# Placing the experts' first tile with 0/1 marks and split rows, and a reordered end of attention

## The diff under test

The marks become plain 0/1 in fp32r. GpSimd splits the 9 tiles of x into an fp32r high part and the remainder, most of it during the last head; TensorE places the two parts with two fp32r products per tile in place of one fp32 product. The gate factors are placed by nine more fp32 products of one column, VectorE copies that column out, and ScalarE applies it while it copies the placed tile. VectorE works out the late gains behind the marks; the list of tiles waits for the gain column, and ScalarE's expert work now waits for the list and all scaled rows. ScalarE scales four late tiles behind the copy of the placed tile. At the end of attention, the last full value product is cut in two halves, the early logits are worked out and turned earlier, and several copies change their order.

```diff
@@ GpSimd
+            def split_x(tiles, cols, n):
...
+                pool.tensor_copy(high, src).then_inc(x_high, 1)
+                pool.wait_ge(x_high, n)
+                pool.tensor_tensor(low, src, high.bitcast(F32), ALU.subtract).then_inc(x_split, 1)
+
+            pool.wait_ge(pv_done, GH * (NH - 1))
+            pool.wait_ge(x_written, GH * (NH - 1))
+            for n, t in enumerate(range(EARLY, TPH)):
+                split_x(range(t, t + 1), slice(0, SETTLED), n + 1)
+            for t in range(EARLY):
+                pool.wait_ge(x_written, GH * (NH - 1) + t // 2 + 1)
+                split_x(range(t, t + 1), slice(0, D), LATE + t + 1)
+            pool.wait_ge(x_written, NIT * GB)
+            split_x(range(EARLY, TPH), slice(SETTLED, D), TPH + 1)
@@ TensorE, last tile of attention
+                    if last_tile:
+                        pv_begin(values[0], it - values[1])
+                        pv(values[0], values_bank(values[0]), 0)
+                        pe.wait_ge(logits_copied, 1)
+                        pe.transpose(score_banks[:, 4, 0:P], early_logitT[:, :], ident[:, :]).then_inc(logits_turned, 1)
...
-                    if final and s == SB - 2:
-                        pe.wait_ge(wg_landed, 32)
-                        pe.wait_ge(last_d_copied, 1)
-                        early_logits().then_inc(logits_done, 1)
+                    if last_tile:
+                        pe.wait_ge(x_written, NIT * GB - 2)
+                        turn_last_d(1)
+                        pv(values[0], values_bank(values[0]), 1)
@@ TensorE, placing
             def place_first(t):
 
                 pe.wait_ge(onehot_ready, t + 1)
-                return pe.matmul(first_fill, onehot[:, t, :], x_tok[:, t, :], start=(t == 0), stop=(t == TPH - 1))
+                pe.wait_ge(x_split, LATE + t + 1 if t < EARLY else TPH + 1)
+                parts = x_early_parts[t] if t < EARLY else x_late_parts[:, t - EARLY]
+                pe.matmul(first_fill, onehot[:, t, :], parts[:, 0, :], start=(t == 0), stop=False)
+                return pe.matmul(first_fill, onehot[:, t, :], parts[:, 1, :], start=False, stop=(t == TPH - 1))
+
+            def place_gains():
+
+                pe.wait_ge(gain_ready, 2)
+                for t in range(TPH):
+                    last = pe.matmul(gain_bank, onehot[:, t, :].bitcast(F32), gain[:, t:t + 1], start=(t == 0), stop=(t == TPH - 1))
+                last.then_inc(gains_placed, 1)
...
-            place_first(0)
             pe.wait_ge(logits_copied, 2)
...
                          ).then_inc(logits_turned, 1)
+            place_first(0)
             place_first(1)
             late_ranks()
             for t in range(2, TPH):
                 last = place_first(t)
             last.then_inc(first_placed, 1)
+            place_gains()
@@ ScalarE
-            act.wait_ge(gain_ready, 2)
-            for t in range(EARLY, TPH):
-                scale(t)
-
             act.wait_ge(first_placed, 1)
+            act.wait_ge(gain_row_ready, 1)
...
-                act.activation(placed[:, cols], first_fill[:, cols], ACT.Copy).then_inc(placed_copied, 1)
+                act.activation(placed[:, cols], first_fill[:, cols], ACT.Copy, scale=gain_row[:, 0:1]).then_inc(placed_copied, 1)
+            act.wait_ge(gain_ready, 2)
+            scale(EARLY)
...
             last.then_inc(xs_copied, 1)
+            for t in range(EARLY + 1, TPH):
+                scale(t)
...
+            act.wait_ge(lists_done, 1)
+            act.wait_ge(x_scaled, TPH)
             act.wait_ge(y1_copied, 1)
@@ VectorE, end of attention
                     pick(0)
+                    take_o(GB - 1, it)
                     invert_gain(0)
-                    for k in (GB - 2, GB - 1):
-                        take_o(k, it)
@@ VectorE, late batch
             pick(1)
-            invert_gain(1)
             place(1)
-            dve.wait_ge(gain_ready, 2)
             for t in range(EARLY, TPH):
                 mark(t)
+            invert_gain(1)
+            index(1)
...
+            dve.wait_ge(gains_placed, 1)
+            dve.tensor_copy(gain_row[:, :], gain_bank).then_inc(gain_row_ready, 1)
```

More of the change, by code:

```diff
@@ L64, in build @@
     AHEAD = 4
-    X_EARLY_IN = 9 * D * 4 + 512
+    X_EARLY_IN = 5 * D * 4
+    SETTLED = (NH - 1) * DH
     G_RING = 4
@@ L219, in build @@
         slot_f = small("slot_f", [TPH])
-        onehot = small("onehot", [TPH, P])
+        onehot = small("onehot", [TPH, P], F32R)
         over = small("over", [NE, NE])
@@ L237, in build @@
         sorted_part = small("sorted_part", [TPH])
+        gain_row = small("gain_row", [1])
         slot_idx = sb("slot_idx", [P, TPH], U32, top_at)
@@ L262, in build @@
         qT = sb("qT", [P, 2, 2, TPH * P], F32R)
+        late_parts_at = logitT_at + 3 * P * 4
+        x_late_parts = sb("x_late_parts", [P, TPH - EARLY, 2, D], F32R, late_parts_at)
+        v_at = logitT_at - 2 * KT * B * DH * 4
+        x_early_parts = [sb(f"x_early_parts{n}", [P, 2, D], F32R, at)
+                         for n, at in enumerate((v_at, q_turned_at, kT_at, kT_at + 2 * D * 4))]
+        assert late_parts_at + (TPH - EARLY) * 2 * D * 4 <= ring_at[3] + 512 and 2 * D <= KT * B * DH
         first_raw = sb("first_raw", [P, S + Q0 * P], F32, x_tok_at + (TPH - 4) * D * 4)
@@ L276, in build @@
         assert cursor[0] <= nc.sbuf_usable_end
-        assert kT_at <= ring_at[3] + X_EARLY_IN and ring_at[3] + (TPH - EARLY) * D * 4 <= kT_at
+        assert ring_at[3] + X_EARLY_IN + EARLY * D * 4 <= kT_at and ring_at[3] + (TPH - EARLY) * D * 4 <= ring_at[3] + X_EARLY_IN
         assert kT_at <= small_from and small_at[0] <= kT_end - TPH * P * 4
@@ L285, in build @@
         early_logit_bank, logit_bank = score_banks[:, 5, :], score_banks[:, 3, :]
+        last_unit_bank = score_banks[:, 3, :]
         batches = [range(0, EARLY), range(EARLY, TPH)]
@@ L292, in build @@
         first_fill = score_banks[:, 1, :]
+        gain_bank = score_banks[:, 0, 0:1]
         placed_bank = [spare_bank, turn[0]]
@@ L323, in build @@
         gain_ready = sem("gain_ready")
+        x_high = sem("x_high")
+        x_split = sem("x_split")
+        gains_placed = sem("gains_placed")
+        gain_row_ready = sem("gain_row_ready")
+        lists_done = sem("lists_done")
         x_scaled = sem("x_scaled")
@@ L849, in _ @@
                     pool_q_sum((n + 1) % 2, (n + 1) // 2 + (n + 1) % 2)
+            def split_x(tiles, cols, n):
+                late = tiles.start >= EARLY
+                src = x_tok[:, tiles.start:tiles.stop, cols]
+                if late:
+                    first = tiles.start - EARLY
+                    high, low = (x_late_parts[:, first:first + len(tiles), part, cols] for part in range(2))
+                else:
+                    src = x_tok[:, tiles.start, cols]
+                    high, low = (x_early_parts[tiles.start][:, part, cols] for part in range(2))
+                pool.tensor_copy(high, src).then_inc(x_high, 1)
[10 more added lines that the diff above has]
+            split_x(range(EARLY, TPH), slice(SETTLED, D), TPH + 1)
             pool.wait_ge(xs_zeroed, 16 * ZERO_PARTS)
@@ L947, in qk, with pv @@
                     last.then_inc(qk_done, 1)
-            def pv(k, bank):
+            def pv(k, bank, part=None):
                 tiles = groups[k][0]
@@ L955, in pv @@
                     todo = [(j, tiles[0], half, half * TAIL, TAIL) for j in range(KT) for half in range(B)]
+                if part is not None:
+                    todo = todo[part * KT:(part + 1) * KT]
                 for j, t, half, col, cols in todo:
@@ L961, in pv @@
                                      start=(j == 0), stop=(j == KT - 1))
-                last.then_inc(pv_done, 1)
+                if part != 0:
+                    last.then_inc(pv_done, 1)
             def pv_begin(k, it):
@@ L1001, in pe_body @@
                     bank, other = banks_of(s, first)
-                    in_turn = wide and not (first and s == 1)
+                    last_tile, last_but_one = final and s == SB - 1, final and s == SB - 2
+                    in_turn = wide and not (first and s == 1) and not last_tile
                     def score(order):
@@ L1024, in pe_body @@
                     pe.wait_ge(exp_done, g + 1)
-                    if unit and not in_turn and not begin:
+                    if last_tile:
+                        pe.wait_ge(prep_copied, units_done)
+                        turn_unit(last_unit_bank)
+                    elif unit and not in_turn and not begin:
                         turn_unit(unit_bank(s, first))
@@ L1049, in pe_body @@
                         turn_unit(bank)
-                    if values:
+                    if values and not last_tile:
                         pv_begin(values[0], it - values[1])
@@ L1057, in pe_body @@
                     else:
-                        pe.wait_ge(pt_copied_act, copied_act if wide else copied_act - 1)
```

(42 more changed lines are left out.)

## What the kernel has to compute

```python
# attention, B=2, 8 heads, 1152 keys, 576 pooled queries, 64 wide
q_pool = q.reshape(B, H, S // 2, 2, D).mean(axis=3)
scores = scale * np.matmul(q_pool, k.transpose(0, 1, 3, 2))
attn = np.exp(scores - scores.max(-1)); attn /= attn.sum(-1) + 1e-9
x = np.matmul(attn, v)                      # -> 1152 rows of 512
# top-1 of 8 experts, each row scaled by its gate
logits = x @ w_gate
e_idx = np.argmax(logits, axis=1)
gate_w = probs[np.arange(N), e_idx]         # softmax of the logits
eom = 1.0 / (1.0 + np.exp(-(x @ w_output_gate)))
for e in range(E):
    mask = e_idx == e
    h = np.maximum(x[mask] @ w1[e], 0.0)    # 512 -> 1024 -> 512
    out[mask] = gate_w[mask, None] * eom[mask, e, None] * (h @ w2[e])
# dense layer, 512 -> 2048 -> 512
h = x @ w_in
g = h * np.tanh(np.log1p(np.exp(h)))
out = g @ w_out
```

## Where the time went without the edit

| what | value |
|---|---|
| median of 3 runs | 671.48 us |
| profiled execution | 671.54 us, span 669.8 us, granted clock 0.998 |
| TensorE busy | 656.2 us, 98% of the span |
| VectorE, ScalarE, GpSimd busy | 483.5, 429.3, 92.2 us |
| first mark of the late batch begins (VectorE) | 279.29 us |
| placed tile is copied from 284.29, first expert product begins | 286.16 us |
| ScalarE's first ReLU of that tile begins | 288.39 us |
| transfer of the second tile's rows is issued | 288.40 us |
| these rows are first used by TensorE | 295.23 us |

### Its profile

The page is one execution under the profiler, slowest core; times in us unless marked ns, Lnnn a source line. Parts: engine busy times, 40 slices in busy tenths (PEclk is TensorE's granted clock), DMA queues, the critical chain, the costliest instruction groups (busy, mean ns, idle before and its releaser), DMA issues.

```text
span 669.8 us, 14826 instructions
## 1 busy us (share of the span) xinstructions
PE 656.2 (98%) x5135; PEld 589.2 (88%) x5135; DVE 483.5 (72%) x1140; ACT 429.3 (64%) x879; POOL 92.2 (14%) x136
## 2 busy tenths in 40 slices
PE   8999999999999999899999999999999999999996
PEld 7899999989999998389989999999998988899995
DVE  5666767667676674766666676677999998887873
ACT  6877778777777786556564666566766554545542
POOL 7704131322223000400000000000000000101001
PEclk9999999999999999999999999999999999999999
DMA  7799969897987403289971850043000000101001
GB/s 181 180 274 231 258 158 256 195 266 186 269 193 202 100 1 120 109 281 399 394 301 31 318 217 17 25 149 111 31 0 1 1 1 0 38 11 47 1 1 47
DMA packets 95352, 93.84 MB, mean 140 GB/s; under 512 B 41920, under 2 KB 70976, under 8 KB 94784
## 3 DMA queue, kind: packets, MB, share of 16 engines
q1 hardware_dynamic: 91536, 84.39, 43.3%
q10 hardware_dynamic: 2320, 4.00, 1.9%
q0 software_dynamic: 1440, 4.72, 1.8%
HBM read 59.80 MB, written 16.78 MB: 114 GB/s over the span
## 4 chain that ended last, share of the span: by engine, by line
PE 89%; DVE 5%; ACT 3%; issue 1%; DMA 1%; POOL 0%; ACTq 0%; DVEq 0%
PE score_banks L1247 14%; PE score_banks L959 11%; PE score_banks L1277 11%; PE turn L974 11%; PE score_banks L1262 10%; PE score_banks L1299 8%; PE score_banks L931 5%; PE score_banks L932 5%; PE turn L1299 4%; PE score_banks L937 2%; PE turn L881 1%; PE turn L1234 1%; PE turn L1225 1%; PE score_banks L1158 1%; DMA raw_k<-k 1%
## 5 line engine op out<-in xcount | busy, mean ns | idle before, releaser
L1353 ACT ACTIVATE probT<-turn 128x384 f32<-128x384 f32 (+2 forms) x184 | 88.4, 491 | 43.2 <-PE turn L974 38.8
L974 PE MATMUL turn<-ident,prob 128*128 128x128 f32 x648 | 101.7, 277 | 0.1
L1247 PEld LDWEIGHTS score_banks<-xsT,w_slot 128*128 128x128 f32 x832 | 94.6, 192 | 2.1 <-issue 1.3
L1247 PE MATMUL score_banks<-xsT,w_slot 128*128 x832 | 95.1, 275 | 0.7 <-ACT xsT L1492 0.7
L1347 ACT ACTIVATE prob<-score_banks,nmax 128x1152 f32<-128x1152 f32 x72 | 87.9, 1221 | 3.8 <-DVE nmax L1624 3.1
L974 PEld LDWEIGHTS turn<-ident,prob 128*128 128x128 f32 x648 | 76.8, 141 | 12.0 <-issue 5.5
L959 PE MATMUL score_banks<-probT,v_sb 128*64 128x128 f32 (+1 forms) x1440 | 80.1, 265 | 0.6 <-ACT probT L1353 0.6
L931 PE MATMUL score_banks<-kT,qT 128*128 128x384 f32 x192 | 78.2, 407 | 0.7 <-ACT prob L1347 0.6
L959 PEld LDWEIGHTS score_banks<-probT,v_sb 128*64 128x64 f32 x1440 | 71.3, 137 | 8.6 <-issue 6.0
L1614 DVE TENSOR_REDUCE nmax_part<-score_banks 128x1 f32<-128x768 f32 x72 | 68.7, 954 | 8.2 <-PE score_banks L932 3.0
L1853 DVE TENSOR_TENSOR w_lo<-w_slot,w_hi 128x512 fp32r<-128x512 f32 x104 | 69.2, 688 | 3.3 <-ACT w_hi L1518 3.2
(11 more groups left out here) (258 smaller groups left out, 1304.0 us busy)
## 6 DMA issues: line engine op xcount, KB each, us to landing
w_slot<-moe_w SPq DMA_DIRECT2D x16, 2048.0 KB, 16.9
slots_dram<-zeros SPq DMA_DIRECT2D x8, 1472.0 KB, 11.7
raw_k<-k SPq DMA_DIRECT2D x16, 288.0 KB, 6.8
v_sb<-v SPq DMA_DIRECT2D x16, 288.0 KB, 4.8
w_in_sb<-moe_w_in SPq DMA_DIRECT2D x2, 2048.0 KB, 7.7
w_out_sb<-moe_w_out SPq DMA_DIRECT2D x2, 2048.0 KB, 9.3
raw_q<-q SPq DMA_DIRECT2D x14, 256.0 KB, 3.7
qT<-q_hi SPq DMA_DIRECT2D x28, 128.0 KB, 2.5
```

The lines of the kernel that those rows point to most:

```text
L974: last = pe.transpose(bank[:, (j - begin) * P:(j - begin + 1) * P], prob[:, s % 2, j * P:(j + 1) * P], ident[:, :])
L1247: last = pe.matmul(h1_bank[f % 4][:, 0:P], w1_e[:, d, f * P:(f + 1) * P], xsT[:, d, bass.ds((t % XS_RING) * P, P)], start=(d == 0), stop=( ...
L1353: act.activation(probT[:, pt_of[s], begin * P:end * P], banks_of(s, first)[c % 2][:, 0:(end - begin) * P], ACT.Copy).then_inc(pt_copied_ac ...
```

## Timing with the edit

The edit hardly moved the run time (+0.23%).

The changed kernel takes 672.96 us, the median of 12 runs (672.25 to 674.47), against 671.47 us of the kernel before: ratio 1.0023, interval 1.0014 to 1.0031. It is slower by some 0.2%, where 669.4 us and a range up to 671.0 had been forecast. The profiled execution took 673.33 us with a span of 671.5 us and a mean granted clock of 0.992 (before: 671.54, 669.8, 0.998).

A forecast was written before the change was run, and what follows sets the result against it. The bound was the chain joining attention to the experts, where TensorE pauses for VectorE and ScalarE. Expert products about 3.7 us earlier, some given back, summed to 2.5 us less, shaded to 2.1: 669.4 us, range 668.0 to 671.0.

The forecast's parts named there:

- 1.65 us for the column: Behind placing: one-column passes 1.0 us, copy of the gain column 0.25, one scaling before the turned copy 0.4, all losses.
- a pause behind it: In the first expert products: TensorE runs four of eight output groups, then waits for ScalarE; a loss of 1.2 us.
- the new end of attention: End of attention: halved value product, VectorE choosing experts earlier, output turns no longer waiting 0.93 us; gain 1.8 us.
- the late logits turned before the first placement: Late batch: the 1.05 us first placement no longer precedes this turn; partly hidden by ScalarE's copy, so gain 0.6 us.
- Four VectorE steps off the way to the marks: Gate sum, two gain steps and slot index leave VectorE's path, near 0.20 us each; gain 0.75 us.
- The fp32r products: Placing behind the marks: ten fp32r products take 2.3 us where ten fp32 passes took 4.57; gain 2.25 us.
- The 18 one-column passes: Placing the gate factors on TensorE: at most 0.116 us each, estimated as a loss of 1.0 us in all.
- a scaling behind it: One scaling in front of the turned copy of the placed tile, a loss of 0.4 us.
- The forecast's own slower case: Passes cost 0.116 us each, list and late stores each pause 2 us, attention end gives 0.93: about 672.3 us; chance 0.07.
- the list's delay for ScalarE: The list of tiles, ended at 286.46 before, waits for the gain column and ScalarE for the list; pause 1.2 us.
- the same pause: TensorE's 1.2 us wait for ScalarE in the expert products, said to also cover the second tile's later-stored rows.

## Looking back

### Why the prediction was wrong

**The main cause.** The gate factors of the placed tile became a column of their own, and this gain column went into the path of all that follows: 18 passes of one column, a copy, and what waited behind the copy. Placing ended 4.85 us earlier than before (279.41, not 284.26), and the column's way took 3.37 us of this lead: 2.24 until the placed tile was copied, which now waited for the column, and 1.13 until it was turned, some 1.0 of them a wait for the experts' bounds (the tile at which each expert begins), which VectorE worked out behind the column. Slow TensorE work took 1.97 us, 0.39 in the turns and 1.58 in the expert products, with the granted clock at 0.50 until 288.4. The last 0.88 us, most of them a wait, went to the late rows of the second tile. Together that is 6.22 us, so these rows were turned 1.37 us later than before, and the time rose from 671.47 to 672.96 us.

The runs bear out the column's part. With the column and every wait for it left out, the list of tiles worked out without it, and two of the five late tiles scaled ahead of the placed tile's copy, the kernel took 669.18 us, against 672.96 us as the change has it. Of the 3.8 us between the two, 1.1 came back by order alone (the bounds and the starts of the list worked out in front of the column's copy, the late tiles scaled early: 671.85 us). Another 1.5, by the medians, came back when the gain products were given 128 columns in place of one (670.39 us, which lies between five runs near 669.7 and five near 671.1; in the profiled one, a short one, the clock stayed at 1.00). The last 1.2 us stand between that kernel and the one without the column, whose first expert product began 2.0 us earlier, but whose clock fell for some 3.4 us.

That 669.18 us is near the forecast of 669.4 is chance. The forecast had charged 1.65 us for the column and 1.2 us for a pause behind it; without these two its gains sum to 5.4 us, some 666.1 us. The kernel without the column was only 2.3 us faster than the one before: its turns again began 1.06 us after the bounds were copied, as in the changed kernel, and at the fallen clock its 64 first expert products took 9.03 us in place of 7.41.

**The first half of the sum came close.** The forecast gave 1.8 us for the new end of attention; the last turn of the output came 2.00 us earlier. It gave 0.6 for the late logits turned before the first placement; 0.25 came, as TensorE then waited 0.49 us for ScalarE's copy of the logits. Four VectorE steps off the way to the marks: 0.75 forecast, 0.57 measured. The fp32r products: 2.25 forecast, 2.03 measured, at 0.23 us each. Together 4.85 us at the end of placing, where 5.4 had been summed.

**The step that failed first: the gain column's price.** The 18 one-column passes were put at 1.0 us, as an estimate below the 0.116 us of an expert pass; they took 1.92 us on the chain, 0.107 each. Widening them to 128 columns raised the 2.06 us that they take in the timeline only to 2.17, so with one column or 128 a pass here cost nearly the same. With the copy the column cost 2.24 us, where 1.25 had been put for passes and copy; the 0.4 put for a scaling behind it did not show, as ScalarE did that scaling while TensorE waited for the bounds. The Trainium skill, in "TensorE: Matmul & The Clock Gate", section "LDWEIGHTS (loading the stationary operand)", puts a load at the number of its columns divided by 1.2, in ns, which is 107 ns for 128 columns; the trace agrees in the spacing of the passes, 0.107 us, while the row of a single load there lasts 0.188 to 0.192 us and overlaps the next. That the loads set the spacing is not shown by a run.

The forecast's own slower case, given a chance of 0.07, had these passes at 0.116 us each, two pauses of 2 us and only 0.93 us from the end of attention. It was put at 672.3 us, but its terms add up to some 673.7. That the time came out close to 672.3 is chance too: the passes cost nearly that much, but the end of attention gave 2.00 us and the two pauses came to 0.72 us.

**The step that was left out: the bounds behind the column.** In the trace VectorE took its steps in the order in which they stand: it was idle for 2.77 us in front of the column's copy, with the experts' bounds behind it, and TensorE needs the bounds before it turns the placed tile. The turn began 1.56 us after that tile's copy had begun; with the column taken nine steps later, 0.53 us after it. That alone brought the median from 672.96 to 671.90 us, though four of its ten runs stayed at 672.77 to 673.58. The prediction priced the list's delay for ScalarE, 1.2 us, but not the bounds' for TensorE.

**The step that was taken for granted: the clock.** The sum took the 64 expert products at 7.41 us, which they cost while the granted clock stood at 1.00. After 2 us of one-column products, TensorE paused for 1.92 us, and the granted clock fell to 0.50, 1.2 of 2.4 GHz, from 281.6 to 288.4; the 64 products took 8.99 us. The pause of 1.2 us that had been forecast inside them did not show: they began only 1.09 us earlier than before, not 3.7, and even at full clock the first four of their eight groups would have ended at some 288.8 (an estimate from half of the 7.41 us), when ScalarE's first ReLU had begun, at 288.65. The same page of the Trainium skill, section "What's actually happening", has the clock either at 1.2 or at 2.4 GHz; the trace agrees, 0.50 or 1.00 in every stretch between 278 and 298 us but those in which it changes.

**The late stores were not hidden.** The forecast let the second tile's rows fall into the same pause. The late tiles were scaled behind the copies of the placed tile, the transfer of the rows was issued at 293.70 in place of 288.40, and TensorE waited 0.72 us for them.

**Why early rows or a filled pause alone did not help.** In the changed kernel the slow products and the late rows ended close together. With the rows alone made early, the wait for them went, but the kernel stayed at 673.56 us: the clock fell again, and the 64 products took 10.17 us. With ten extra turns in TensorE's pause it stayed at 673.31 us, and the five runs in which the clock held (mean 0.997 to 0.999) were no faster than the five in which it did not; that the rows held the end in these five is inferred. Once list and rows were both out of the way, widening the gain products was worth 1.46 us by the medians.

What stays open: what makes the clock fall. In the changed kernel it fell 0.3 us after the one-column products, in the kernel without gain products 0.4 us after the expert products had begun. Open too is why half of the runs with 128-column products took 1.4 us longer than the others.

### What to carry to other kernels

A small side value that is needed before a big one can move on is priced by its whole way: its passes, at what a narrow pass was measured to cost, its copy, and all that stands behind that copy in its engine's order. Put a wait for it as late in the queue as its user allows, and work that doesn't need it in front. Where two paths hold the end within a microsecond of each other, repair both before judging either.

### What was not expected of the hardware

- A fp32 product with one moving column cost nearly as much as one with 128: 18 passes took 2.06 us with one column and 2.17 us with 128.
- With one-column products in front of a pause of 0.83 us the granted clock fell to 0.50; with 128-column products over the same time, in front of the same pause, it stayed at 1.00 in the profiled execution, and the mean clock of three of the ten runs says that it did not always. Without these products it fell as well. The dips lasted from 3.4 to 6.8 us, and their start moved from profile to profile (281.6 in the changed kernel, 283.0 with ten extra turns, 284.2 with the rows early).
- GpSimd's 18 splitting steps during the last head (0.56 to 1.31 us each) did not slow TensorE: it was 0.06 us ahead of the kernel before at a value product in their midst (256.80 us, not 256.86) and still at turns near their end (261.24, not 261.30).
